# A fused attention and two-FFN kernel: another attention stage, its weight product in three rounded passes, the first q loads on ScalarE's queue

## The chip, the cores and the metric

The kernel runs on one core of one Trainium2 chip. The metric is the device time of one execution in microseconds (us), from three runs: 1117.5, 1117.67 and 1117.76, median 1117.67. Instruction times come from one profiled execution, which took 1117.52 us, with a span of 1115.7 us in the trace (1.82 us lie around the span).

## What is computed

```python
qn = q / (np.linalg.norm(q, axis=1, keepdims=True) + 1e-06)   # q, k, v: 6016 x 256, norms over the 6016 rows
kn = k / (np.linalg.norm(k, axis=1, keepdims=True) + 1e-06)
s = kn.T @ qn / tau                                           # 256 x 256
a = np.exp(s - s.max(-1, keepdims=True))
a /= a.sum(-1, keepdims=True) + 1e-09
x = v @ a
h = x @ w_in1;  x2 = (h - np.tanh(h)) @ w_out1                # d_model 256, d_ff 2048
h = x2 @ w_in2; g = np.where(h > 0, h, np.exp(np.minimum(h, 0)) - 1)
out = g @ w_out2
```

All of it is fp32. The kernel computes x @ w_in1 as v @ (a @ w_in1): it forms the 256 x 2048 product WF = a @ w_in1 once ("the weight product"), and v enters the first FFN directly.

## The kernel before

There is no scheduler: each engine's program is written out in order, and the engines wait for one another by counting semaphores. TensorE (PE), VectorE (DVE), ScalarE (ACT), GpSimd (POOL) and the DMA queue of SyncE (SP) each have one function.

**Attention stage (to 83 us).** q and k are read in 14 chunks of 1 to 4 "rows" (a row is 128 x 256, one token per partition; 47 rows in all) into a ring of six buffers each, `k_ring` and `q_ring`. SP issues every load; from the seventh chunk on it waits (L273, L274) until PE and ACT have done with the buffer. For each row PE does two fp32 score matmuls (`scores`, L349 to L354), one for each half m of the 256 rows of s; an fp32 matmul stands in the trace as two instructions. ACT squares each chunk (L527) into `k_sq` and `q_sq`, and DVE adds the squares up with a strided reduction over the chunk's rows and the running sum (L671); ACT may not square the next chunk before DVE has reduced the last one (L526). Before the last chunk PE waits for all sums (L369) and multiplies them with a column of ones to get the squared norms (L371). From there a chain runs over ACT (square root, L549), DVE (six small steps, L706 to L711, then a diagonal, L713), PE (spread over the partitions, L385), ACT (L558) and DVE (scale and row maximum, L719, L722) to ACT's exp (L554), the row sums and their reciprocals on DVE, the division of the probabilities (L728), PE's transposes (L360) and the copy `aT`. PE fills the chain with the score matmuls of m = 1 of the last two chunks, which it kept back (L381 to L391).

**Weight product (L397 to L407).** Eight pieces n of 128 x 512: `WF_ORDER` lists (g, m), column group and row half. Each is two fp32 matmuls, so four instructions in the trace (L403). ACT rounds each piece to fp32r (`wf_hi`, L532) and DVE forms the rest (`wf_lo`, L657 by `split_wf`); four PSUM banks take the eight pieces, so those of g = 2 and 3 wait for `wf_split`.

**The two FFN blocks (from 83 us to the end).** Every matmul there is three fp32r passes, hi*hi, lo*hi and hi*lo (L344 to L346), over 12 tiles of tokens and 16 units each. ACT and DVE form tanh or exp, round and split between. The first unit waits for `wf_split` and for v's split (L413, L417). The weights w_out1, w_in2 and w_out2 are split piece by piece beside the first tiles (`side_work`, L67).

Of the kernel before, what the change touches and what calls it, by code (L numbers as in the profile page):

```python
# [35 lines left out]
P = 128  # L36
# [14 lines left out]
CHUNKS = [1, 2, 2, 2] + [4] * 10  # L51
ROW0 = [sum(CHUNKS[:i]) for i in range(len(CHUNKS))]
CH = max(CHUNKS)
RING = 6
SUM_ROW = CH + 1 if len(CHUNKS) % 2 else 0
assert sum(CHUNKS) == ROWS

# [22 lines left out]
WF_ORDER = [(0, 0), (1, 0), (0, 1), (1, 1), (2, 0), (2, 1), (3, 0), (3, 1)]  # L80
# [7 lines left out]
def attention_ffn_kernel(nc, q, k, v, tau, w_in1, w_out1, w_in2, w_out2, out):  # L88
    ctx = ExitStack()
    with ctx:  # L90
# [26 lines left out]
        row_sum = sb("row_sum", [P, CC])  # L117


        with ExitStack() as early:  # L120
            k_ring = [sb(f"k_ring{i}", [P, CH, C], stack=early) for i in range(RING)]
            q_ring = [sb(f"q_ring{i}", [P, CH, C], stack=early) for i in range(RING)]

            k_sq, q_sq = sb("k_sq", [P, CH + 2, C], stack=early), sb("q_sq", [P, CH + 2, C], stack=early)
            prob = sb("prob", [P, CC, C], stack=early)

            rq_diag, rq = sb("rq_diag", [P, CC, P], stack=early), sb("rq", [P, C], stack=early)
        with ExitStack() as early:
            w_in2_raw = sb("w_in2_raw", [P, CC * F], stack=early)
# [18 lines left out]
        scores_ps, aT_ps, wf_ps = x2_ps, h2_ps, (h2_ps, out_ps)  # L148
# [5 lines left out]
        loaded_tau, loaded_v, loaded_w_in1 = sem("loaded_tau"), sem("loaded_v"), sem("loaded_w_in1")  # L154
# [10 lines left out]
        sum_guarded, prob_ready, prob_transposed = sem("sum_guarded"), sem("prob_ready"), sem("prob_transposed")  # L165
# [92 lines left out]
        def _(sp):  # L258
# [12 lines left out]
            for i, rows in enumerate(CHUNKS):  # L271
# [60 lines left out]
        def _(pool):  # L332
# [4 lines left out]
                                    base=0, pattern=[[-1, P]], channel_multiplier=1).then_inc(ident_ready, 1)  # L337


        @block.tensor  # L340
        def _(pe):
# [15 lines left out]
            def transpose_prob(m):  # L357
                pe.wait_ge(prob_ready, m + 1)
# [4 lines left out]
            for i in range(len(CHUNKS)):  # L363
                pe.wait_ge(loaded_k[i % RING], 16 * (i // RING + 1))
                pe.wait_ge(loaded_q[i % RING], 16 * (i // RING + 1))
                if i == len(CHUNKS) - 1:

                    pe.wait_ge(ones_ready, 1)
                    pe.wait_ge(summed, 2 * len(CHUNKS))  # L369
                    for col, (sq, m) in enumerate(((q_sq, 0), (q_sq, 1), (k_sq, 0), (k_sq, 1))):  # L370
                        last = nc.tensor.matmul(norms_ps[:, col:col + 1], sq[:, SUM_ROW, m * P:(m + 1) * P], ones[:, 0:1],  # L371
# [3 lines left out]
                if i < len(CHUNKS) - 2:  # L375
# [5 lines left out]
            scores(i - 1, 1, range(1))  # L381
            pe.wait_ge(rq_on_diagonal, CC)
            for m in range(CC):

                last = nc.tensor.matmul(rq_ps[:, m * P:(m + 1) * P], ones[:, :], rq_diag[:, m, :], start=m == 0, stop=True,  # L385
                                        skip_group_check=True)
            last.then_inc(rq_spread, 1)
# [464 lines left out]
```

## Time and profile before

| | |
|---|---|
| median of 3 runs | 1117.67 us |
| profiled execution, and its span | 1117.52 us, 1115.7 us |
| PE busy | 1091.5 us (98%) |
| DVE busy | 728.2 us (65%) |
| ACT busy | 532.9 us (48%) |
| POOL busy | 0.8 us (7 instructions) |
| HBM read, written | 26.87 MB, 6.16 MB |

Busy time is what an engine's instructions cover. The share of 98% is nearly all FFN; the change lies in the first 83 us, so that stretch has to be read by itself: who waits there, and for whom.

### The profile page before, as it was taken

How to read it: one execution, taken by the hardware profiler on the slowest of the kernel's cores; microseconds unless marked ns; L12 is line 12 of the kernel's file. 1: busy time of each engine (PE TensorE's matmuls, PEld its weight loads, DVE VectorE, ACT ScalarE, POOL GpSimd, SP SyncE). 2: the span in 40 equal slices, each digit the busy share in tenths (PEclk: the TensorE clock that was granted, in tenths of full speed). 3: DMA queues.
4: the chain of work that ended last, by engine and by line, in shares of the span. 5: the costliest groups of instructions: out<-in, count | busy, mean ns of one | idle time of the engine just before them, and what ended most of it. 6: DMA issues, size and time to landing. Idle time of an engine off the chain costs nothing.

```text
span 1115.7 us, 14119 instructions
## 1 busy us (share of the span) xinstructions
PE 1091.5 (98%) x4892; PEld 907.4 (81%) x4892; DVE 728.2 (65%) x1136; ACT 532.9 (48%) x889; POOL 0.8 (0%) x7
## 2 busy tenths in 40 slices
PE   8589999999999999999999999999999999999998
PEld 7458788888888888888888888888888888888898
DVE  7957766666666666666666576566665666666565
ACT  5446545544544544444444454454454454444443
POOL 0000000000000000000000000000000000000000
PEclk9889999999999999999999999999999999999999
DMA  9733001001011011011010010110110000000010
GB/s 351 261 95 88 7 1 20 10 10 19 1 20 19 1 19 19 0 19 19 0 19 12 7 19 0 19 19 0 19 19 0 14 13 6 0 3 17 1 20 15
DMA packets 105421, 33.42 MB, mean 30 GB/s; under 512 B 96816, under 2 KB 101552, under 8 KB 104880
## 3 DMA queue, kind: packets, MB, share of 16 engines
q1 hardware_dynamic: 105392, 33.04, 11.6%
q8 instruction: 17, 0.28, 0.1%
q14 instruction: 12, 0.10, 0.0%
HBM read 26.87 MB, written 6.16 MB: 30 GB/s over the span
## 4 chain that ended last, share of the span: by engine, by line
PE 93%; issue 4%; DVE 1%; ACT 1%; DMA 0%; SPq 0%; ACTq 0%; DVEq 0%
PE h_ps L344 15%; PE h_ps L346 15%; PE h_ps L345 15%; PE x_ps L344 8%; PE x_ps L345 8%; PE x_ps L346 8%; PE out_ps L344 8%; PE out_ps L345 8%; PE out_ps L346 8%; PE h_ps L403 1%; PE out_ps L403 1%; PE x_ps L352 0%; DVE q_sq L671 0%; DMA k_ring<-k_dram 0%; DVE g_lo L657 0%
## 5 line engine op out<-in xcount | busy, mean ns | idle before, releaser
L657 DVE TENSOR_TENSOR g_lo<-g,g_hi 128x512 fp32r<-128x512 f32 (+1 forms) x384 | 261.4, 681 | 225.1 <-ACT g_hi L598 116.6
L598 ACT ACTIVATE g_hi<-g 128x512 fp32r<-128x512 f32 (+1 forms) x192 | 119.5, 622 | 205.6 <-DVE g L766 205.2
L584 ACT ACTIVATE g_hi<-g 128x512 fp32r<-128x512 f32 (+1 forms) x192 | 119.7, 624 | 131.9 <-PE x_ps L346 70.4
L591 ACT ACTIVATE g<-h_ps 128x512 f32<-128x512 f32 (+1 forms) x192 | 113.1, 589 | 137.1 <-PE h_ps L346 136.2
L747 DVE TENSOR_TENSOR g<-h_ps,g 128x512 f32<-128x512 f32 (+1 forms) x192 | 129.6, 675 | 30.1 <-ACT g L577 29.9
L344 PE MATMUL h_ps<-vT_hi,wf_hi 128*128 128x512 f32 (+1 forms) x384 | 148.3, 386 | 0.0
L344 PE MATMUL x_ps<-g_hi,w_out_hi 128*128 128x512 f32 (+1 forms) x384 | 147.9, 385 | 0.2
L344 PE MATMUL h_ps<-x_hi,w_in_hi 128*128 128x512 f32 (+1 forms) x384 | 147.9, 385 | 0.1
L346 PE MATMUL h_ps<-x_hi,w_in_lo 128*128 128x512 f32 (+1 forms) x384 | 147.9, 385 | 0.0
L345 PE MATMUL h_ps<-x_lo,w_in_hi 128*128 128x512 f32 (+1 forms) x384 | 147.9, 385 | 0.0
L346 PE MATMUL h_ps<-vT_hi,wf_lo 128*128 128x512 f32 (+1 forms) x384 | 147.9, 385 | 0.0
L762 DVE TENSOR_SCALAR g<-g 128x512 f32<-128x512 f32 (+1 forms) x192 | 81.0, 422 | 102.3 <-ACT g L591 101.8
L345 PE MATMUL h_ps<-vT_lo,wf_hi 128*128 128x512 f32 (+1 forms) x384 | 147.8, 385 | 0.0
L345 PE MATMUL x_ps<-g_lo,w_out_hi 128*128 128x512 f32 (+1 forms) x384 | 147.7, 385 | 0.0
L346 PE MATMUL x_ps<-g_hi,w_out_lo 128*128 128x512 f32 (+1 forms) x384 | 147.7, 385 | 0.0
L577 ACT ACTIVATE g<-h_ps 128x512 f32<-128x512 f32 (+1 forms) x192 | 112.8, 587 | 54.3 <-PE h_ps L346 54.3
L346 PE MATMUL out_ps<-g_hi,w_out_lo 128*128 128x512 f32 x352 | 137.2, 390 | 0.0
L345 PE MATMUL out_ps<-g_lo,w_out_hi 128*128 128x512 f32 x352 | 137.1, 390 | 0.0
L344 PE MATMUL out_ps<-g_hi,w_out_hi 128*128 128x512 f32 x352 | 137.1, 389 | 0.0
L766 DVE TENSOR_TENSOR g<-h_ps,g 128x512 f32<-128x512 f32 (+1 forms) x192 | 130.6, 680 | 6.1
L344 PEld LDWEIGHTS x_ps<-g_hi,w_out_hi 128*128 128x128 f32 x384 | 72.1, 188 | 15.0 <-DVE g_lo L657 1.2
L344 PEld LDWEIGHTS h_ps<-vT_hi,wf_hi 128*128 128x128 f32 x384 | 72.1, 188 | 15.0 <-DVE g L747 0.5
(85 smaller groups left out, 1112.9 us busy)
## 6 DMA issues: line engine op xcount, KB each, us to landing
v_blocks<-v_dram SPq DMA_DIRECT2D x88, 64.0 KB, 2.2
out_dram<-out_sb SPq DMA_DIRECT2D x88, 64.0 KB, 1.8
k_ring<-k_dram SPq DMA_DIRECT2D x10, 512.0 KB, 8.4
q_ring<-q_dram SPq DMA_DIRECT2D x10, 512.0 KB, 9.3
stage_a<-moe_w_in_dram SPq DMA_DIRECT2D x1, 2048.0 KB, 13.0
stage_b<-moe_w_out_dram SPq DMA_DIRECT2D x1, 2048.0 KB, 8.5
w_in_raw<-moe_w_in_dram SPq DMA_DIRECT2D x1, 2048.0 KB, 9.4
stage_a<-moe_w_out_dram SPq DMA_DIRECT2D x1, 2048.0 KB, 8.4
```

Of the source, the lines that this page charges most:

```text
L344: nc.tensor.matmul(ps, w_hi, m_hi, start=start, stop=False, **kw)
L345: nc.tensor.matmul(ps, w_hi, m_lo, start=False, stop=False, **kw)
L346: return nc.tensor.matmul(ps, w_lo, m_hi, start=False, stop=stop, **kw)
L403: last = nc.tensor.matmul(wf_ps[g % 2][m][:, :], aT[:, d, m * P:(m + 1) * P], w_in1_sb[:, d, g * 512:(g + 1) * 512], start=d == 0, stop=d ...
L577: nc.scalar.activation(g1[i % 2][:, 0:n], h1_ps[i % 2][:, 0:n], ACT.Tanh).then_inc(tanh_ready, 1)
L584: nc.scalar.activation(g1_hi[i % 2][:, 0:n], g1[i % 2][:, 0:n], ACT.Copy).then_inc(g1_rounded, 1)
L591: nc.scalar.activation(g2[i % 2][:, 0:n], h2_ps[i % 2][:, 0:n], ACT.Exp).then_inc(exp2_ready, 1)
L598: nc.scalar.activation(g2_hi[i % 2][:, 0:n], g2[i % 2][:, 0:n], ACT.Copy).then_inc(g2_rounded, 1)
L657: return nc.vector.tensor_tensor(lo, x, hi.bitcast(F32), ALU.subtract)
L747: nc.vector.tensor_tensor(g1[i % 2][:, 0:n], h1_ps[i % 2][:, 0:n], g1[i % 2][:, 0:n], ALU.subtract).then_inc(g1_ready, 1)
L762: nc.vector.tensor_scalar(g2[i % 2][:, 0:n], g2[i % 2][:, 0:n], 1.0, -1.0, ALU.min, ALU.add).then_inc(elu_low, 1)
L766: nc.vector.tensor_tensor(g2[i % 2][:, 0:n], h2_ps[i % 2][:, 0:n], g2[i % 2][:, 0:n], ALU.max).then_inc(g2_ready, 1)
```

## The change

- The chunks are 1, 1, 2, 3, then nine of 4, then 2, 2 (15 of them).
- The k loads stay on SP's queue; the q loads of the first four chunks are issued by ACT, ahead of its other work. tau's load moves from behind the first chunk to behind the seventh.
- The squares of the first three chunks are written straight into a running sum of four rows (`k_acc`, `q_acc`); later ones are added to it by DVE as whole tiles with a plain two-input add, which writes as many elements as it reads from one input. The four rows are folded to two before the last chunk and to one at its end.
- PE holds back m = 1 of the last four chunks (TAIL = 4) in place of two, and the spreading of the norms stands after the first of them.
- w_in1 is loaded in four pieces. ACT rounds each to `w_in1_hi` (which lies where two of the ring buffers lay), three of them ahead of the square root and one behind it. POOL forms the rest `w_in1_lo` in place of `stage_a`, four subtractions of 128 x 1024.
- The probabilities are transposed without division; ACT and DVE round and split them (`aT_hi`, `aT_lo`), and the division comes in with the rounding of WF (`scale=inv_sum`).
- The weight product is three fp32r passes of two matmuls for each piece, in the order of all g for m = 0, then all for m = 1.

```diff
-CHUNKS = [1, 2, 2, 2] + [4] * 10
+CHUNKS = [1, 1, 2, 3] + [4] * 9 + [2, 2]
-WF_ORDER = [(0, 0), (1, 0), (0, 1), (1, 1), (2, 0), (2, 1), (3, 0), (3, 1)]
+WF_ORDER = [(0, 0), (1, 0), (2, 0), (3, 0), (0, 1), (1, 1), (2, 1), (3, 1)]
...
-        scores_ps, aT_ps, wf_ps = x2_ps, h2_ps, (h2_ps, out_ps)
+        scores_ps, aT_ps = x2_ps, h2_ps
+        wf_ps = out_ps + x2_ps + out_ps + h2_ps
...
@@ sync: only k here for the first Q_BESIDE = 4 chunks, tau after chunk RING = 6 @@
+                    if ring is k_ring or i >= Q_BESIDE:
-                if i == 0:
+                if i == RING:
+            for g in range(GROUPS):
+                sp.dma_start(stage_a[:, g * CC * 512:(g + 1) * CC * 512].rearrange("p (a f) -> p a f", a=CC),
+                             w_in1_rows[:, :, g * 512:(g + 1) * 512]).then_inc(loaded_w_in1[g], 16)
@@ gpsimd @@
+            for g in range(GROUPS):
+                pool.wait_ge(w_in1_rounded, g + 1)
+                nc.gpsimd.tensor_tensor(w_in1_lo[:, g, :, :], stage_a[...], w_in1_hi[:, g, :, :].bitcast(F32), ALU.subtract).then_inc(w_in1_split, 1)
@@ tensor @@
+            for i in range(LAST - TAIL + 1, LAST + 1):
+                if i == LAST - TAIL + 2:
+                    pe.wait_ge(rq_on_diagonal, CC)
+                    for m in range(CC):
+                        last = nc.tensor.matmul(rq_ps[:, m * P:(m + 1) * P], ones[:, :], rq_diag[:, m, :], ...)
+                    last.then_inc(rq_spread, 1)
+                last = scores(i, 1, range(CHUNKS[i]))
...
             for n, (g, m) in enumerate(WF_ORDER):
+                pe.wait_ge(aT_ready[m], 1)
+                pe.wait_ge(w_in1_rounded, g + 1)
+                if n in (4, 5):
+                    pe.wait_ge(wf_split, n - 3)
+                for d in range(CC):
+                    nc.tensor.matmul(wf_ps[n][:, :], aT_hi[:, d, rows], w_in1_hi[:, g, d, :], start=d == 0, stop=False)
+                pe.wait_ge(w_in1_split, g + 1)
+                for d in range(CC):
+                    nc.tensor.matmul(wf_ps[n][:, :], aT_hi[:, d, rows], w_in1_lo[:, g, d, :], start=False, stop=False)
+                pe.wait_ge(aT_split[m], 1)
+                for d in range(CC):
+                    last = nc.tensor.matmul(wf_ps[n][:, :], aT_lo[:, d, rows], w_in1_hi[:, g, d, :], start=False, stop=d == CC - 1)
@@ scalar @@
+            for i in range(Q_BESIDE):
+                act.dma_start(q_ring[i][:, 0:CHUNKS[i], :], q_rows[:, ROW0[i]:ROW0[i] + CHUNKS[i], :]).then_inc(loaded_q[i], 16)
...
-                    nc.scalar.activation(sq[:, first:first + rows, :], ring[i % RING][:, 0:rows, :], ACT.Square).then_inc(squared, 1)
+                    if i > DIRECT:
+                        act.wait_ge(summed, summed_through(i - 1, x))
+                    to = acc[:, ROW0[i]:ROW0[i] + rows, :] if i < DIRECT else sq[:, 0:rows, :]
+                    nc.scalar.activation(to, ring[i % RING][:, 0:rows, :], ACT.Square).then_inc(squared, 1)
+            def round_w_in1(g):
+                act.wait_ge(loaded_w_in1[g], 16)
+                if g == 0:
+                    act.wait_ge(chunk_multiplied, LAST - TAIL + 1)
+                nc.scalar.activation(w_in1_hi[:, g, :, :], stage_a[...], ACT.Copy).then_inc(w_in1_rounded, 1)
@@ vector @@
-                    nc.vector.tensor_reduce(sq[:, to, :], sq[:, a:b, :].rearrange("p r c -> p c r"), AX.X, ALU.add).then_inc(summed, 1)
+                    add_rows(x, rows, acc[:, 0:rows, :], sq[:, 0:rows, :]).then_inc(summed, 1)
```

On PE, behind the norm matmuls and up to the first piece of the weight product, before (`x_ps` rows are score matmuls, `rq_diag` the spreading of the norms, `prob` the transposes, `aT` the weight product):

```order
L371 MATMUL out_ps<-ones,k_sq 128x1 x2
L352 MATMUL x_ps<-q_ring,k_ring 128x256 x5
L385 MATMUL out_ps<-rq_diag,ones 128x128 [waits rq_on_diagonal]
L385 MATMUL out_ps<-rq_diag,ones 128x128
L352 MATMUL x_ps<-q_ring,k_ring 128x256 x6
L360 MATMUL h_ps<-ident,prob 128x128 [waits prob_ready]
L360 MATMUL h_ps<-ident,prob 128x128
L352 MATMUL x_ps<-q_ring,k_ring 128x256
L403 MATMUL h_ps<-stage_a,aT 128x512 [waits aT_ready0,loaded_w_in1]
L403 MATMUL h_ps<-stage_a,aT 128x512
```

Twelve score matmuls are left for this place, five, six and one, the last of them while the transposed probabilities are copied. The same place after:

```order
L383 MATMUL x_ps<-q_ring,k_ring 128x256 x6
L417 MATMUL out_ps<-rq_diag,ones 128x128 [waits rq_on_diagonal]
L417 MATMUL out_ps<-rq_diag,ones 128x128
L383 MATMUL x_ps<-q_ring,k_ring 128x256 x8
L391 MATMUL h_ps<-ident,prob 128x128 [waits exp_ready]
L391 MATMUL h_ps<-ident,prob 128x128
L431 MATMUL out_ps<-w_in_hi,aT_hi 128x512 [waits w_in1_rounded,aT_ready0]
L431 MATMUL out_ps<-w_in_hi,aT_hi 128x512
L434 MATMUL out_ps<-w_in_lo,aT_hi 128x512 [waits w_in1_split]
L434 MATMUL out_ps<-w_in_lo,aT_hi 128x512
L437 MATMUL out_ps<-w_in_hi,aT_lo 128x512 [waits aT_split0]
L437 MATMUL out_ps<-w_in_hi,aT_lo 128x512
```

Now there are fourteen, six and eight, and none beside the copy; each pass of a piece has a wait of its own.

On ACT, from the last square to exp, before (`root` are the norms, `rq` the spread ones):

```order
L527 ACTIVATE q_sq<-q_ring 128x1024 [waits summed,loaded_q1]
L547 ACT_TABLE_LOAD
L547 ACTIVATE table_warm<-ones 128x1
L549 ACTIVATE root<-out_ps 128x4 [waits norms_ready]
L550 ACT_TABLE_LOAD
L550 ACTIVATE table_warm<-ones 128x1
L558 ACTIVATE rq<-out_ps 128x256 [waits rq_spread]
L554 ACTIVATE prob,row_sum<-prob,neg_max 128x256 [waits max_ready]
```

Here the norms' root comes right behind the squares. After (`w_in_hi` is the rounded w_in1):

```order
L564 ACTIVATE q_sq<-q_ring 128x512 [waits summed,loaded_q2]
L590 ACTIVATE w_in_hi<-stage_a 128x1024 [waits chunk_multiplied,loaded_w_in1_0]
L590 ACTIVATE w_in_hi<-stage_a 128x1024 [waits loaded_w_in1_1]
L590 ACTIVATE w_in_hi<-stage_a 128x1024 [waits loaded_w_in1_2]
L596 ACTIVATE root<-out_ps 128x4 [waits norms_ready]
L597 ACT_TABLE_LOAD
L597 ACTIVATE table_warm<-ones 128x1
L590 ACTIVATE w_in_hi<-stage_a 128x1024 [waits loaded_w_in1_3]
L611 ACTIVATE rq<-out_ps 128x256 [waits rq_spread]
L602 ACTIVATE prob,row_sum<-prob,neg_max 128x256 [waits max_ready]
```

Three roundings of w_in1 now stand ahead of the square root and one ahead of the copy of the spread norms; the first table load has moved from behind the squares to the start of ACT's program, behind its four q loads.

## Rows read from the trace of the kernel before

**Rows 1.** Three stretches: each engine's busy us (instructions), PE's clock, DMA share, GB/s.

```profile
43.50:58.40 14.90, 0.00 (x0) 0.01 (x1) 14.84 (x8) 6.99 (x8) 0.00 (x0) 0.65 0.49 149
58.40:69.30 10.90, 10.45 (x38) 8.51 (x38) 3.27 (x15) 3.03 (x7) 0.00 (x0) 0.69 0.00 1
...
83.00:1116.00 1033.00, 1028.69 (x4658) 859.79 (x4656) 662.70 (x1075) 494.21 (x837) 0.00 (x0) 1.00 0.07 13
```

**Rows 2.** Waits from 40 to 112 us: waiter, releaser, total us, times, longest.

```profile
PE out_ps L371 <- DVE q_sq L671: 15.1, 1, 15.1
```

**Rows 3.** Timeline, the start: start us, us, instruction [idle before <-releaser].

```profile
0.75 0.38 SPq L276 DMA_DIRECT2D k_ring<-k_dram  x1
1.19 0.42 SPq L276 DMA_DIRECT2D q_ring<-q_dram  x1
...
2.93 1.28 ACT L527 ACT_TABLE_LOAD   x1 [2.93 <-DMA k_ring<-k_dram]
...
3.51 2.05 PE L352 MATMUL x_ps<-q_ring,k_ring 128*128 128x256 f32 x4 [3.51 <-DMA q_ring<-q_dram]
...
6.71 36.63 PE L352 MATMUL x_ps<-q_ring,k_ring 128*128 128x256 f32 x160 [1.15 <-DMA q_ring<-q_dram]
```

**Rows 4.** Timeline, SP's issues: each waits for PE to finish a 4-row chunk.

```profile
17.47 0.33 SPq L276 DMA_DIRECT2D k_ring<-k_dram  x1
...
20.92 0.33 SPq L276 DMA_DIRECT2D k_ring<-k_dram  x1
```

**Rows 5.** Groups by shape: busy us, mean ns | idle before.

```profile
L671 DVE TENSOR_REDUCE k_sq<-k_sq 128x256 f32<-128x1280 f32 x10 | 23.8, 2381 | 0.2 <-ACT k_sq L527 0.2
L527 ACT ACTIVATE k_sq<-k_ring 128x1024 f32<-128x1024 f32 x10 | 10.6, 1058 | 11.7 <-DVE k_sq L671 11.7
L657 DVE TENSOR_TENSOR g_lo<-g,g_hi 128x512 fp32r<-128x512 f32 x352 | 243.6, 692 | 214.3 <-ACT g_hi L598 115.2 <-ACT g_hi L584 96.8
...
L657 DVE TENSOR_TENSOR g_lo<-g,g_hi 128x384 fp32r<-128x384 f32 x32 | 17.8, 557 | 10.8 <-ACT g_hi L584 8.9 <-ACT g_hi L598 1.3
```

**Rows 6.** The stretch in which PE's clock rises again.

```profile
65.00:66.00 1.00, 1.00 (x7) 0.92 (x7) 0.07 (x1) 0.39 (x1) 0.00 (x0) 0.96 0.00 0
```

**Rows 7.** Timeline from the norm matmuls to the FFN.

```profile
58.42 0.99 PE L371 MATMUL out_ps<-ones,q_sq 128*128 128x1 f32 x4 [15.08 <-DVE q_sq L671]
...
60.12 4.61 PE L352 MATMUL x_ps<-q_ring,k_ring 128*128 128x256 f32 x10
60.30 0.17 ACT L549 ACTIVATE root<-out_ps 128x4 f32<-128x4 f32 x1 [3.82 <-PE out_ps L371]
...
61.81 0.48 DVE L713 TENSOR_SCALAR rq_diag<-ident,inv_norm 128x128 f32<-128x128 f32 x2
...
65.44 0.39 ACT L558 ACTIVATE rq<-out_ps 128x256 f32<-128x256 f32 x1 [3.46 <-PE out_ps L385]
...
66.90 0.51 ACT L554 ACTIVATE prob<-prob,neg_max 128x256 f32<-128x256 f32 x1 [1.07 <-DVE neg_max L722]
...
68.33 0.44 PE L360 MATMUL h_ps<-ident,prob 128*128 128x128 f32 x2 [0.33 <-DVE prob L728]
...
69.33 1.96 PE L403 MATMUL h_ps<-stage_a,aT 128*128 128x512 f32 x4
...
82.96 0.79 PE L344 MATMUL h_ps<-vT_hi,wf_hi 128*128 128x512 f32 x1
...
83.59 0.39 PE L345 MATMUL h_ps<-vT_lo,wf_hi 128*128 128x512 f32 x1
...
83.82 0.40 PE L346 MATMUL h_ps<-vT_hi,wf_lo 128*128 128x512 f32 x1
```

**Rows 8.** The costliest group on GpSimd.

```profile
L336 POOL TENSOR_SCALAR_AFFINE_SELECT ident<-ident 128x128 f32<-128x128 f32 x1 | 0.3, 292 | 0.2 <-POOL ident L334 0.2
```

**Rows 9.** The stretch of steady loading, columns as in Rows 1.

```profile
10.00:40.00 30.00, 30.00 (x140) 26.37 (x139) 29.76 (x15) 14.53 (x15) 0.00 (x0) 1.00 1.03 406
```

**Rows 10.** w_in1's load: KB, us from issue to landing.

```profile
stage_a<-moe_w_in_dram SPq DMA_DIRECT2D x1, 2048.0 KB, 13.0
```

More of the change, by code:

```diff
@@ L54 @@
 RING = 6
-SUM_ROW = CH + 1 if len(CHUNKS) % 2 else 0
-assert sum(CHUNKS) == ROWS
+DIRECT = 3
+Q_BESIDE = 4
+TAIL = 4
+LAST = len(CHUNKS) - 1
+FREED_FIRST = [i % RING for i in (LAST - TAIL - 1, LAST - TAIL)]
+assert sum(CHUNKS) == ROWS and sum(CHUNKS[:DIRECT]) == CH and CHUNKS[LAST] == 2
 BLOCK = 32
@@ L78, with summed_through @@
 SPLIT_ORDER = ["w_out1", "w_in2", "w_out2"]
-WF_ORDER = [(0, 0), (1, 0), (0, 1), (1, 1), (2, 0), (2, 1), (3, 0), (3, 1)]
+WF_ORDER = [(0, 0), (1, 0), (2, 0), (3, 0), (0, 1), (1, 1), (2, 1), (3, 1)]
+def summed_through(i, x):
+    return 2 * (i - DIRECT) + x + 1 + (2 if i == LAST else 0)
+SUMMED_FOLD = [summed_through(LAST - 1, 1) + x + 1 for x in range(2)]
+SUMMED_ALL = summed_through(LAST, 1) + 2
 def pieces_split(name, piece):
@@ L374, in _ @@
                 last = scores(i, 0, range(CHUNKS[i]))
-                if i < len(CHUNKS) - 2:
+                if i <= LAST - TAIL:
                     scores(i, 1, range(CHUNKS[i])).then_inc(chunk_multiplied, 1)
             last.then_inc(scores_ready, 1)
[L381 to L386, printed above, removed]
@@ L387, in _ @@
[L387 to L389 removed]
+            for i in range(LAST - TAIL + 1, LAST + 1):
+                if i == LAST - TAIL + 2:
+                    pe.wait_ge(rq_on_diagonal, CC)
+                    for m in range(CC):
+                        last = nc.tensor.matmul(rq_ps[:, m * P:(m + 1) * P], ones[:, :], rq_diag[:, m, :], start=m == 0, stop=True,
+                                                skip_group_check=True)
+                    last.then_inc(rq_spread, 1)
+                last = scores(i, 1, range(CHUNKS[i]))
@@ L722, in _, with split_aT @@
                 nc.vector.tensor_reduce(neg_max[:, m:m + 1], prob[:, m, :], AX.X, ALU.max, negate=True).then_inc(max_ready, 1)
+            def split_aT(m):
+                dve.wait_ge(aT_ready[m], 1)
+                rows = slice(m * P, (m + 1) * P)
+                minus(aT_lo[:, :, rows], aT_ps[m][:, 0:C].rearrange("p (d c) -> p d c", d=CC), aT_hi[:, :, rows]).then_inc(aT_split[m], 1)
+            split_aT(0)
+            for m in range(CC):
                 dve.wait_ge(exp_ready, m + 1)
```

133 lines of the change are left out of this document (76 added, 57 removed).

## The prediction

> **What bounds the kernel now.** I read the page first, for the shares (PE 98% busy), then the stretches, the waits, and the timeline of the first 83 us. Behind 83 us PE is busy for 1028.7 of 1033 us at the full clock [rows 1]: this part is the FFN, the change leaves it alone, and it is only shifted by whatever the first 83 us lose or gain. Ahead of it PE stands still once, from 43.3 to 58.4 us, and the waits name DVE's last sum of squares, 15.1 us [rows 2]. DVE is busy for all of that stretch while ACT is half idle: its reduction takes 2381 ns for a chunk of q or k, ACT's square 1058 ns [rows 5]. So the first stage is bound by DVE's strided reductions, not by loads or PE. The idleness costs twice: the mean clock is 0.65 in the idle stretch and 0.69 in the one behind it [rows 1], that is, PE sits at the lower of its two levels (1.2 GHz of 2.4) and works there until about 65 us [rows 6]. Last comes the weight product, from 69.33 to 82.96 us [rows 7].
>
> The change should therefore be read as a new path of PE from its first matmul to its first FFN matmul, now at 82.96 us. I build that path, then test each wait in it.
>
> **1. Start.** k is issued at 0.75 and q at 1.19, and PE starts at 3.51 on q [rows 3]. With q issued by ACT at the time of k, PE starts 0.5 us earlier, at about 3.0. tau's load goes from behind the first chunk, which takes one issue of 0.4 us off SP's queue there. ACT pays four issues of some 0.4 us and the table load (1.28 us, [rows 3]) before its first square, so it squares from about 4.2 us, as before. In the trace before, PE had to wait again until 6.71 us for the second chunk. Now that chunk has one row, lands about 0.5 us behind the first, and I expect PE to run on.
>
> **2. Clock at the start.** The 160 instructions from 6.71 on take 36.6 us [rows 3], but at the pace of [rows 4], 3.45 us for 16 instructions, 0.216 us each, they would take 34.6. The rest, 2 us, is work at half the rate: at 0.43 us each until about 10.3 us, 3.6 us behind the start of unbroken work. The second sample is longer: work from 58.4, risen at 65.0 [rows 6, 7], 6.6 us. The new stretch starts from 3.0 unbroken, so the clock rises between 6.6 and 9.6. I take the first, as it is the same stream of matmuls from the same start; the other costs 3 us at half rate, 1.5 us.
>
> **3. To the norms.** 160 score instructions stand ahead of the norm matmuls (35 rows for both halves, 10 and 2 more chunks' rows for one: 140 + 20). 8.4 are done by 6.6 us, 151.6 x 0.216 = 32.8, so PE is there at 39.4 us.
>
> Are the sums there? A two-input fp32 subtraction takes 692 ns at 512 columns and 557 at 384 [rows 5]: 1.05 ns a column, so 1.23 us at 1024. A chunk costs ACT 2 x 1.06, DVE 2 x 1.23 = 2.5 us, PE 3.45. The loads run at 406 GB/s [rows 9], 2.6 us for a chunk's 1.05 MB. The 12.3 MB of q and k end near 33 us, DVE's last adds and folds (four of 0.69 us, two of 0.4, and what it lags, 1 to 2 us) near 37.5. That is 2 us ahead of PE; the 15.1 us wait goes to zero, and so does the idleness that lowered the clock.
>
> **4. Norms to the product.** The eight norm instructions took 1.70 us at the low level [rows 7], 0.85 now: 40.2. Six score matmuls, twelve instructions: 42.8. The chain needs 2.17 us from the end of the norms to the end of the diagonal (60.12 to 62.29, [rows 7]): 42.4, so it is hidden with 0.4 us to spare, if ACT is free at 40.2. It rounds three pieces of w_in1 first, 1.06 us each, from 35.2 (PE done with chunk 10) or from their landing: 38.4. Then root, table load, fourth rounding end at 43.1. Spreading: four instructions of half the columns, 0.43: 43.2. Eight score matmuls: 46.7. exp was ready 1.97 us behind the start of the rq copy (65.44 to 67.41 [rows 7]), so at 45.4, hidden; the row sum, its reciprocal and the division are off the path. Transposes to the product took 1.0 us (68.33 to 69.33); one score matmul that used to fill it is gone, but the time is the copy's: 47.7.
>
> **5. The product.** Before, 32 fp32 instructions, 13.6 us [rows 7]. After, 8 pieces x 6 fp32r matmuls, at 0.23 us (83.59 to 83.82): 11.04, and the second pair of transposes 0.27. It ends at 59.0. aT_lo is ready at 48.5, wanted at 48.6; wf_split(0), wanted at 53.6, comes near 51.7. For such near misses I add 0.4: the FFN starts at 59.4.
>
> **GpSimd's price.** No row shows a subtraction there. From [rows 8], 292 ns for 128 columns with overhead, eight times that is 2.3 us for 1024; the lower bound is nothing seen from outside (it is hidden). Pieces are rounded at 36.2, 37.3, 38.4 and 43.1, so at 2.3 us the rests come at 38.5, 40.8, 43.1 and 45.4. They are wanted at 48.1, 49.9, 51.3 and 52.7: even at 4 us each nothing waits.
>
> **Sum.** 82.96 - 59.4 = 23.6 us. On the profiled execution, 1117.52 - 23.6 = **1094.0 us** (that execution lies 0.15 below the median, which I neglect). By parts: 15.1 the wait; 3.9 PE's earlier arrival at the norms (39.4 in place of 43.3: the start, the idle gap and half-rate work that go, and two score matmuls fewer ahead of them); 2.6 from the norms to the product (10.9 us before, 8.3 now, for the clock); the rest, 1.9 to 2.0, the product. What becomes late next is nothing in the stage but PE itself; w_in2's load, issued on the last score matmul, and v's arrive 20 us earlier with everything else.
>
> **Rivals.**
>
> *A, GpSimd and VectorE hinder each other.* Rows 8's engine has been silent in this kernel, so no row speaks against it. The mechanism: while a GpSimd subtraction runs, VectorE's two-input adds and its small norm steps wait for its end. The subtractions run from 36.2 to 43.1, over the last adds (to 37.5) and the norm chain (40.2 to 42.4). With 2.3 us for one, a VectorE step that meets a subtraction waits up to that. If one is met, in a chain with 0.4 us of cover, it is 2 us, 1096; if all three are passed first, the sums' last 1.5 us follow at 43.1, PE waits from 39.4 to 44.6, 5.2 us, and the time is 1099. I price it at 1097.5.
> The Trainium skill has this as a rule ("SBUF — State Buffer", section "SBUF: two separate sides"): the port pair that the two engines share is an exclusive lock for a whole instruction, and a VectorE operation with two SBUF inputs is among those that block. No run here has shown it yet. Its "GPSIMD Engine Reference" (section "Elementwise — side-by-side cycle accounting") has 4497 ns for a 2048-column fp32 add; half of that, an estimate, is 2.2 us, near my bound from Rows 8, and would leave the sum as it is.
>
> *B, ACT gets to the root late.* w_in1 landed 13.0 us after its issue at 29.0 [rows 10], at 42.0. If its third piece lands then, root comes at 43.1 in place of 40.2, the diagonal at 45.3, and PE stands from 42.8: 2.5 us, 1096.5. Against it: 14.4 MB at 406 GB/s end near 38 us. The same price holds if the adds are 1.4 us rather than 1.23, or the loads lag: PE then waits 1 to 3 us for the sums.
>
> *C, slower than before.* GpSimd's subtraction is so slow that it bounds the product. Piece 4 is wanted at 52.7; the gain of 23.6 is used up once its rest comes at 76.3, so at (76.3 - 36.2) / 4 = 10 us each, over four times my upper row. At 11 us the time is 1094 + 28 = 1122 with the clock's fall left out.
>
> *D, the 15 us do not go*, because DVE's pace is set by something else than the strided read: with adds of 2.38 us the stage would keep its end near 57, and little more than the product's 2 us and something of the start would be won, 1114. The subtractions at 692 ns for 512 columns speak against it.
>
> **How the numbers follow.** Forecast 64%, A 18%, B 13%, C 2%, D 3%. The forecast's own range is 1092.4 to 1096: below, if the waits of 0.4 and the 1.0 us of handover shrink; above, the late clock (1.5). The range reaches into A: 1092.2 to 1098.5. Within 0.2% (2.2 us, what a measurement of this kernel can tell) of 1117.67 no case ends; faster by more takes all but C and an unforeseen 1%.
>
> **What would show it.** Right: no PE wait for a DVE sum at the norms, which start at 39 to 40; PE's clock at 1.00 from 10 us on; first FFN matmul at 59 to 60 us; 48 product matmuls, 0.23 us apart. Wrong: norm matmuls released by DVE behind a POOL subtraction (A); a root behind a w_in1 rounding that waited for its DMA (B); product matmuls waiting for POOL (C); sums ending beyond 50 us (D).

## The result: a fifth of the gain that was forecast

The changed kernel takes 1113.11 us (median of 7 runs, 1112.48 to 1115.09), against 1117.55 for the kernel before, timed beside it (7 runs, 1116.53 to 1117.76). The ratio is 0.9966, 95% interval 0.9954 to 0.9978 (here and below, ratios are to the kernel before, timed beside each version). So it is faster, by 4.4 us, where 23.6 were forecast. The profiled execution took 1112.82 us.

The page of the changed kernel, its first part:

```profile
PE 1097.3 (99%) x4908; PEld 909.4 (82%) x4908; DVE 708.2 (64%) x1135; ACT 536.6 (48%) x895; POOL 10.9 (1%) x11
```

PE is busier than before, 1097.3 us against 1091.5, though the change shortens PE's work. That is the first sign that the loss isn't only in waits.

Stretches of the changed kernel, columns as in [rows 1]:

```profile
40.00:46.00 6.00, 2.11 (x10) 1.52 (x8) 6.00 (x5) 2.48 (x3) 5.56 (x3) 0.94 0.69 140
46.00:52.00 6.00, 5.87 (x18) 5.09 (x19) 1.70 (x10) 2.61 (x4) 3.47 (x2) 0.50 1.01 326
52.00:53.00 1.00, 1.00 (x8) 0.90 (x7) 0.00 (x0) 0.00 (x0) 1.00 (x1) 0.93 0.62 197
68.83:1107.50 1038.67, 1037.79 (x4656) 859.55 (x4655) 662.34 (x1074) 493.90 (x838) 0.00 (x0) 1.00 0.07 13
```

PE's idleness of 15 us is down to about 4, between 40 and 46, and its clock is at the lower level for the six us behind it. The last row is the FFN: 4656 instructions from its first matmul to the last start, 1038.67 us. The same stretch before, from 82.96 to PE's last start at 1112.23, is 1029.27 us (the row of it in [rows 1] has 1028.7 us of PE work for 4658 instructions). The FFN, which neither the diff nor PE's order of instructions touches, became 9.4 us longer.

The start of the changed kernel, timeline:

```profile
0.75 1.86 ACTq L554 DMA_DIRECT2D q_ring<-q_dram  x4
0.75 2.29 SPq L301 DMA_DIRECT2D k_ring<-k_dram  x5
...
3.83 3.75 PE L383 MATMUL x_ps<-q_ring,k_ring 128*128 128x256 f32 x8 [3.83 <-DMA q_ring<-q_dram]
...
8.07 0.63 ACT L564 ACTIVATE k_acc<-k_ring 128x512 f32<-128x512 f32 x1 [2.71 <-DMA k_ring<-k_dram]
...
8.61 1.97 PE L383 MATMUL x_ps<-q_ring,k_ring 128*128 128x256 f32 x8 [1.03 <-DMA q_ring<-q_dram]
...
10.79 0.45 PE L383 MATMUL x_ps<-q_ring,k_ring 128*128 128x256 f32 x1 [0.22 <-DMA q_ring<-q_dram]
```

Both first loads now leave at 0.75, and from issue to landing they take 2.8 us (k) and 2.9 us (q): k lands at 3.5 and q at 3.7. Before, k took less than 2.2 (issued at 0.75, ACT released by it at 2.93, [rows 3]). PE starts 0.3 us later than before, and waits again for the third chunk.

From the last adds to the first FFN matmul, timeline by engine (DVE, POOL, ACT, then PE):

```profile
40.32 0.69 DVE L716 TENSOR_TENSOR q_acc<-q_acc,q_sq 128x512 f32<-128x512 f32 x1
40.92 2.58 DVE L716 TENSOR_TENSOR k_acc<-k_acc 128x256 f32<-128x256 f32 x1
43.43 2.56 DVE L716 TENSOR_TENSOR q_acc<-q_acc 128x256 f32<-128x256 f32 x1
...
49.52 0.48 DVE L778 TENSOR_SCALAR rq_diag<-ident,inv_norm 128x128 f32<-128x128 f32 x2
...
40.44 7.74 POOL L367 TENSOR_TENSOR w_in_lo<-stage_a,w_in_hi 128x1024 fp32r<-128x1024 f32 x3 [38.83 <-ACT w_in_hi L590]
50.71 2.35 POOL L367 TENSOR_TENSOR w_in_lo<-stage_a,w_in_hi 128x1024 fp32r<-128x1024 f32 x1 [2.53 <-ACT w_in_hi L590]
...
48.00 0.17 ACT L596 ACTIVATE root<-out_ps 128x4 f32<-128x4 f32 x1 [4.67 <-PE out_ps L402]
...
46.13 0.98 PE L402 MATMUL out_ps<-ones,q_acc 128*128 128x1 f32 x4 [4.02 <-DVE q_acc L716]
...
57.38 0.74 PE L431 MATMUL out_ps<-w_in_hi,aT_hi 128*128 128x512 f32 x2 [0.47 <-ACT aT_hi L607]
...
68.83 0.39 PE L375 MATMUL h_ps<-vT_hi,wf_hi 128*128 128x512 f32 x1
```

Read it from the PE row of 46.13 upwards. PE came to the norm matmuls at 42.1 (46.13 less 4.02) and waited for DVE's last fold. A fold adds 256 columns and takes 0.41 us (runs below), but these two took 2.58 and 2.56, right after an add of 512 columns that took 0.69. What changed between these rows is POOL: its first subtraction began at 40.44.

And three stretches of the FFN, each as long in both kernels, PE alone; first the kernel before, then the changed one:

```profile
83.00:121.00 38.00, 37.97 (x167) 1.00 0.27 69
178.00:558.00 380.00, 380.00 (x1677) 1.00 0.07 12
1002.23:1102.23 100.00, 99.93 (x541) 1.00 0.06 11
```

```profile
69.00:107.00 38.00, 37.94 (x167) 1.00 0.26 69
164.00:544.00 380.00, 380.00 (x1657) 1.00 0.08 12
997.50:1097.50 100.00, 99.87 (x545) 1.00 0.07 11
```

In the first tile, where only the first block runs, 167 matmuls in 38 us in both. In the middle, where the two blocks take turns, 1677 before and 1657 after in 380 us, with PE never idle and the clock at 1.00: 1.2% slower. In the last 100 us, 541 and 545, so a little faster. For the first 65 of them the first block's last tile, whose matmuls have 384 columns, takes turns with the second block; then the second block is alone. "Spacing" below is the mean distance of FFN matmul starts within groups, in the middle part: 0.2268 us before, 0.2295 after. That part has some 3800 matmuls (863 us / 0.2268), which at 0.0027 more each is 10.3 us; measured from the second block's first matmul to the first block's last tile it is 10.5 (873.5 us against 863.0). The rest gives back 1.1: 0.4 at the start (mostly the gap behind the very first matmul, 0.23 us in place of 0.63) and 0.7 beside the first block's last tile (73.6 us against 74.3). With the second block alone, 44.5 us in both, nothing changes.

### The profile page after: what moved, and what is told of

Read it like the earlier page. It is cut to its first block, busy times and chain, and to the rows that moved or that the text cites. A ratio compares the mean times of both kernels' runs of the same rounds, so it can differ in the third digit from the quotient of the medians.

```text
span 1111.0 us, 14174 instructions
## 1 busy us (share of the span) xinstructions
PE 1097.3 (99%) x4908; PEld 909.4 (82%) x4908; DVE 708.2 (64%) x1135; ACT 536.6 (48%) x895; POOL 10.9 (1%) x11
## 4 chain that ended last, share of the span: by engine, by line
PE 95%; DMA 2%; DVE 2%; ACT 1%; issue 0%; ACTq 0%; SPq 0%
PE h_ps L375 16%; PE h_ps L377 15%; PE h_ps L376 15%; PE x_ps L377 8%; PE x_ps L375 8%; PE out_ps L377 8%; PE out_ps L375 8%; PE x_ps L376 8%; PE out_ps L376 8%; PE x_ps L383 2%; DMA q_ring<-q_dram 2%; DVE q_acc L716 0%; DVE k_acc L716 0%; DVE g_lo L710 0%; PE out_ps L431 0%
## 5 line engine op out<-in xcount | busy, mean ns | idle before, releaser
L376 PEld LDWEIGHTS h_ps<-vT_lo,wf_hi 128*128 128x128 f32 x384 | 72.1, 188 | 15.8
## 6 DMA issues: line engine op xcount, KB each, us to landing
k_ring<-k_dram SPq DMA_DIRECT2D x9, 512.0 KB, 10.5
```

The lines of the kernel that those rows point to most:

```text
L376: nc.tensor.matmul(ps, w_hi, m_lo, start=False, stop=False, **kw)
```

## The theories

For the FFN: the diff adds `aT_lo` (2048 bytes of each partition) and `inv_sum` (a 32-byte slot) ahead of the second block's tiles (w_out2, w_in2, x2, g2, out_sb), so these begin at byte 132512 of a partition in place of 130432. The first block's tiles stay, from byte 16512. *Theory P (placement)*: matmul spacing depends on where these tiles lie relative to the first block's. *Rival Q*: something of the new stage changes the FFN's course, such as a different phase between PE and the other engines, or GpSimd's program.

For the norms: *theory L*, GpSimd's subtraction holds up a VectorE add with two inputs in SBUF, the on-chip memory in which all tiles but the PSUM ones lie (rival A of the prediction). *Rival S*: the folds are slow because the sums come late or because of the loads of w_in1.

For the start: *theory T*, two queues at once make the first loads land later. *Rival*: the loads are no later, PE's start only varies.

## Experiments on the placement of the FFN's tiles

**32 more bytes in the kernel before, and nothing else.** An unused tile behind `row_sum`:

```diff
+        shift = sb("shift", [P, CC])   # 32 bytes: second block from 130464
```

> The kernel before, with one unused tile of 32 bytes per partition added ahead of the second block's tiles, nothing else. Placement theory: FFN matmuls slow down to 0.2295 us from the second tile on, 1117.5 becomes about 1127. Rival: stays 1117.5.

1127.1 us (1126.83 to 1127.51), ratio 1.0085, interval 1.0068 to 1.0102: 9.6 us slower than before, for 32 bytes that nobody reads. The middle of the FFN, in the view used above:

```profile
178.00:558.00 380.00, 380.00 (x1658) 1.00 0.08 12
```

1658 matmuls, as in the changed kernel (1657). The spacing is 0.2295. No instruction was added or moved, so rival Q isn't needed to explain the 9.4 us.

**The changed kernel with the FFN's tiles back at the addresses of before.**

```diff
-        aT_hi, aT_lo = sb("aT_hi", [P, CC, C], F32R), sb("aT_lo", [P, CC, C], F32R)
-        row_sum, inv_sum = sb("row_sum", [P, CC]), sb("inv_sum", [P, CC])
+        aT_hi = sb("aT_hi", [P, CC, C], F32R)
+        sums = sb("row_sum", [P, 2 * CC])
+        row_sum, inv_sum = sums[:, 0:CC], sums[:, CC:2 * CC]
...
+            aT_lo = sb("aT_lo", [P, CC, C], F32R, stack=early)   # among the stage's tiles, where out_sb lies later
```

> The changed kernel with its new small tiles put elsewhere (the reciprocal sums beside the row sums in one tile, the rest of the probabilities in memory that the second block takes over later), so that every FFN tile lies at exactly its address from before the change. Placement theory: FFN matmul spacing 0.2268 us, FFN stretch back to that of the kernel before, time 1113.1 - 9.4 = 1103.5 to 1104. Rival (something else in the new attention stage slows the FFN down): stays near 1113.

1102.91 us (1101.81 to 1105.41), ratio 0.9879, interval 0.9862 to 0.9895: 10.2 us faster than the changed kernel. Its FFN takes 1028.56 us, spacing 0.2267:

```profile
163.00:543.00 380.00, 380.00 (x1678) 1.00 0.07 12
```

With the run before, this shows theory P from both sides: the loss appears without the change and goes with the change kept.

**Which property of the address?** First I thought of 64-byte alignment: in the changed kernel, `inv_sum` with 16 columns, second block from 132544.

```diff
-        row_sum, inv_sum = sb("row_sum", [P, CC]), sb("inv_sum", [P, CC])
+        row_sum, inv_sum = sb("row_sum", [P, CC]), sb("inv_sum", [P, 16])
```

> The changed kernel with 32 bytes of padding ahead of the second FFN block's tiles, so that they start at a multiple of 64 bytes per partition again, as before the change (the small new tile for the reciprocal sums had shifted them by 32). Placement theory: the spacing of FFN matmuls goes from 0.2295 back to 0.2267 us, the stretch from the first FFN matmul to the end from 1042.2 to about 1033 us, the time from 1113.1 to about 1104. Rival (the spacing comes from the way in which the engines fall into step, or from the new attention stage's state): stays within 2 us of 1113.

1109.95 us (1108.48 to 1112.26), ratio 0.9928, interval 0.9911 to 0.9944; the FFN takes 1037.02 us, spacing 0.2291. A miss: only 1.6 of the FFN's 9.4 us come back, so 64-byte alignment is not what counts. (The median gains 3.2; the rest lies ahead of the FFN, where the executions differ, as the section on the norms shows.) The same in the kernel before, with 64 bytes added (`shift` of 16 columns, second block from 130496):

> The kernel before with 64 bytes of padding ahead of the second block's tiles: they start at a multiple of 64 but not of 128. If 128 bytes count: slower than before, 1120 to 1127 (the 64-byte variant of the changed kernel gained 3 of 9 us). If 64 bytes were enough: 1117.5.

1125.94 us (1125.45 to 1126.38), ratio 1.0076, interval 1.0059 to 1.0092; FFN 1037.51 us, spacing 0.2291, the same spacing as the version above. Then 128-byte alignment, in the changed kernel (`inv_sum` with 32 columns, from 132608):

> The changed kernel with padding so that the second block's tiles start at a multiple of 128 bytes, 2176 bytes behind their old place. If what counts is the start modulo 128 bytes: spacing 0.2268, time 1103.5 to 1104, as with the old addresses. If it is the exact place (distance to the first block's tiles): in between or as changed, 1108 to 1113.

1106.3 us (1106.02 to 1107.8), ratio 0.9905, interval 0.9888 to 0.9921; FFN 1032.27 us, spacing 0.2277. Two thirds are back, not all, which neither of the two outcomes expected had. Most of what is left lies where PE passes from one block's matmuls to the other's, 0.2325 us on average there against 0.2270 before; within a block the spacing is 0.2273, against 0.2269.

**The second block's activations alone moved by 32 bytes**, in the kernel before: the unused tile ahead of `x2_hi`, behind the block's weights.

```diff
+        shift = sb("shift", [P, CC])   # ahead of x2_hi: weights stay, x2 and g2 move
```

> The kernel before with 32 bytes of padding behind the second block's weights, so that only its activation tiles (x2, g2, out) are shifted by 32, and weights stay. If it is the moving operand or the tiles that ScalarE and VectorE write: about 1127, as with both shifted. If it is the weights that TensorE loads: 1117.5. A split of the 9.6 us would say that both do.

1136.28 us (1136.15 to 1136.55), ratio 1.0169, interval 1.0152 to 1.0186; FFN 1048.60 us, spacing 0.2317 in the middle:

```profile
178.00:558.00 380.00, 380.00 (x1641) 1.00 0.08 12
```

The FFN loses 19.3 us, twice the 9.7 that moving the whole block cost, and more than any of the outcomes expected. The two versions differ only in where the second block's weights lie, and there this one has the weights at their old place. This suggests that the place of what is multiplied relative to its weights counts as well; a third version, with the weights alone moved, would have told. Here too the loss lies where the blocks take turns: from the first block's last matmul to the end it is 44.57 us against 44.50 before.

**Relative or absolute?** The kernel before with the 32 bytes ahead of `wf_hi`, the first tile of the first block: both blocks move together.

> The kernel before with an unused 32-byte tile ahead of the first block's first tile, so that every tile of the FFN, of both blocks, moves up by 32 bytes and their places relative to each other stay. If only relative places count: spacing 0.2268 us, body 1029.3 us, 1117.5 us as before. If each tile's own alignment counts: slower, as with the 32 bytes ahead of the second block alone (spacing 0.2295, 1127 us) or more, as the first block's tiles are then moved too.

1117.52 us (10 runs, 1116.77 to 1118.12), ratio 1.0001, interval 0.9992 to 1.0011; FFN 1029.24 us:

```profile
178.00:558.00 380.00, 380.00 (x1677) 1.00 0.07 12
```

The same 1677 as before. Every FFN tile lies on another address and nothing changed: what counts is relative. The last placement run gives the second block a new address with the old remainder to the first, modulo 256: `inv_sum` with 64 columns in the changed kernel, from 132736 (116224 bytes, 454 x 256, behind the first block; before it was 113920, 445 x 256).

> The changed kernel with inv_sum grown to 64 columns, so that the tiles of the FFN's second block begin at byte 132736 of a partition: neither the address of before (130432) nor that of the change (132512), but with the same remainder to the first block's tiles (which begin at 16512) modulo 256 bytes as before had. If that remainder sets how far apart the matmuls of both blocks start, the spacing is 0.2268 us and the body 1028.5 to 1029.5 us, so about 1103 us. If another property of the placement counts (a larger modulus, or the address itself), the spacing stays between that of the 128-byte version (0.2277, body 1032.3, 1106 us) and that of the change (0.2295, body 1038.7, 1113 us).

1102.67 us (1102.15 to 1105.21), ratio 0.9873, interval 0.9857 to 0.989; FFN 1028.98 us:

```profile
164.00:544.00 380.00, 380.00 (x1678) 1.00 0.07 12
```

All of it is back. The runs together, by the second block's place behind the first, modulo 256 bytes:

| remainder | kernels | spacing, middle, us | FFN, us |
|---|---|---|---|
| 0 | before; both moved; changed, addresses of before; changed, 132736 | 0.2267 to 0.2268 | 1028.6 to 1029.3 |
| 32 | changed; before + 32 | 0.2295, 0.2295 | 1038.7, 1039.0 |
| 64 | changed, 132544; before + 64 | 0.2291, 0.2291 | 1037.0, 1037.5 |
| 128 | changed, 132608 | 0.2277 | 1032.3 |

Kernels with two quite different attention stages fall on the same spacing when the remainder is the same. What the table does not show is the mechanism: which accesses meet (the loads of weights, the operands that stream in, or what the other engines read and write) was not taken apart. The traces give two hints. The first block slows down in the middle of its own matmuls too: where a second pass (`vT_lo`, `wf_hi`) stands between other passes of that block, the third (`vT_hi`, `wf_lo`) starts 0.2266 us behind it before and 0.2354 in the changed kernel (means of 153 and 151 places). PE reads only tiles of the first block there, and these did not move, so the pair of tiles that PE reads is not enough to explain it. And the loss needs both blocks: it is absent while one block is alone. Beside the first block's last tile the sign turns, in every run alike: 74.3 us at remainder 0, 74.2 at 128, 73.8 at 64 and 73.6 at 32. Why is open.

## Experiments on the norms, GpSimd and the start

**The subtractions later.** One wait ahead of GpSimd's loop, on the seventh step of the norm chain:

```diff
+            pool.wait_ge(norm_step_done, 7)
             for g in range(GROUPS):
```

> The changed kernel with GpSimd's four subtractions held back until VectorE's norm steps are over. Theory that the two engines hinder each other: VectorE's last two adds of 256 columns take 0.4 us each in place of 2.6, the norm matmuls start at about 42 us in place of 46.1, PE's clock does not fall, first FFN matmul at 61 to 63 us in place of 68.8, time 1105 to 1108; some later VectorE step with an SBUF input may now wait for a subtraction instead. Rival (the adds were late for another reason, as a slow small add): they stay at 2.6 us, time unchanged at 1113.

1105.32 us (1104.6 to 1106.82), ratio 0.9889, interval 0.9872 to 0.9905: 7.8 us faster than the changed kernel. Timeline of DVE, POOL and PE:

```profile
39.38 0.68 DVE L717 TENSOR_TENSOR q_acc<-q_acc,q_sq 128x512 f32<-128x512 f32 x1
39.98 0.42 DVE L717 TENSOR_TENSOR k_acc<-k_acc 128x256 f32<-128x256 f32 x1
40.31 0.41 DVE L717 TENSOR_TENSOR q_acc<-q_acc 128x256 f32<-128x256 f32 x1
...
46.26 9.38 POOL L368 TENSOR_TENSOR w_in_lo<-stage_a,w_in_hi 128x1024 fp32r<-128x1024 f32 x4 [44.64 <-DVE rk L781]
...
43.05 0.50 PE L403 MATMUL out_ps<-ones,q_acc 128*128 128x1 f32 x4
...
51.29 0.73 PE L432 MATMUL out_ps<-w_in_hi,aT_hi 128*128 128x512 f32 x2 [0.47 <-ACT aT_hi L608]
...
62.74 0.39 PE L376 MATMUL h_ps<-vT_hi,wf_hi 128*128 128x512 f32 x1
```

The folds take 0.42 and 0.41, the norms start at 43.05 without a wait, the clock never falls, and the FFN starts at 62.74 in place of 68.83. The FFN itself is 1038.63 us long, as in the changed kernel, since its tiles weren't moved: the two losses are separate. Theory L holds, and it fits in detail. A subtraction takes 9.38 / 4 = 2.34 us when nothing is in its way; three in the changed kernel took 7.74, which is 3 x 2.34 and 0.72 more, about the two folds. So the two engines seem to have taken turns, one whole instruction each. The Trainium skill has it so ("SBUF — State Buffer", section "SBUF: two separate sides": the pair of ports is locked for a whole instruction), and the trace agrees, 2.58 us for a fold of 0.41. From 46.26 to 55.6 POOL was again busy beside DVE; there DVE's steps with one input in PSUM kept their length (0.75 us for `wf_lo`, 0.41 for `aT_lo`), and the product had no wait for POOL.

What is held up depends on where the subtractions fall. In the profiled executions of two padded versions above, which have the same attention stage, the folds were through before the first subtraction had an effect (0.42 us each), and the norm chain was hit instead. From the version with 128-byte alignment:

```profile
40.25 9.55 POOL L367 TENSOR_TENSOR w_in_lo<-stage_a,w_in_hi 128x1024 fp32r<-128x1024 f32 x4 [38.63 <-ACT w_in_hi L590]
...
43.33 1.90 DVE L771 TENSOR_SCALAR inv_norm<-root 128x4 f32<-128x4 f32 x1 [2.59 <-ACT root L596]
...
45.67 1.85 DVE L774 TENSOR_TENSOR root<-root,inv_norm 128x4 f32<-128x4 f32 x1
47.56 2.27 DVE L775 TENSOR_SCALAR root<-root 128x4 f32<-128x4 f32 x1
...
50.61 1.22 PE L417 MATMUL out_ps<-rq_diag,ones 128*128 128x128 f32 x4 [5.79 <-DVE rq_diag L778]
```

These three steps took 0.17, 0.16 and 0.17 us in the changed kernel's own trace. Two of them have a single SBUF input, so two inputs are not the condition for every instruction. The reciprocal between them kept its 0.18. PE came to the norms at 41.18 without a wait, stood still for 5.79 us for the diagonal, and started the FFN at 68.99, no sooner than the changed kernel. In the version with `inv_sum` of 16 columns the same steps took 1.36, 1.86 and 2.27 us, PE waited 4.38, and the FFN started at 69.95. In all six traces with the early subtractions PE waited for VectorE, for the folds or for the diagonal, 3.3 to 5.8 us.

**All q loads on SyncE's queue**, which is also the test of the start:

```diff
-Q_BESIDE = 4
+Q_BESIDE = 0
```

> The changed kernel with all q loads on the sync engine's queue again. If the second queue saves issue time at the start: PE starts 0.4 us later and the second chunk later, time 0 to 1 us more. If instead the two queues side by side delay the small chunks (the third chunk landed 6.4 to 6.8 us after its issue): PE's gap from 7.6 to 8.6 us shrinks, norms 0 to 2 us earlier, time 0 to 2 us less.

1112.25 us (1111.15 to 1112.52), ratio 0.9949, interval 0.9933 to 0.9966. Its start:

```profile
0.75 0.39 SPq L301 DMA_DIRECT2D k_ring<-k_dram  x1
1.20 0.42 SPq L301 DMA_DIRECT2D q_ring<-q_dram  x1
...
2.92 0.42 ACT L564 ACTIVATE k_acc<-k_ring 128x256 f32<-128x256 f32 x1 [0.68 <-DMA k_ring<-k_dram]
...
3.52 3.75 PE L383 MATMUL x_ps<-q_ring,k_ring 128*128 128x256 f32 x8 [3.52 <-DMA q_ring<-q_dram]
...
7.59 2.06 PE L383 MATMUL x_ps<-q_ring,k_ring 128*128 128x256 f32 x8 [0.32 <-DMA q_ring<-q_dram]
```

The first k lands 2.2 us behind its issue, as before, and PE starts at 3.52, as before. The third chunk comes about 1 us sooner than with two queues. Theory T is seen in every trace: in the seven with two queues the first k landed 2.6 to 2.8 us behind its issue, in the seven with one queue 2.1 to 2.2. But in time it is nothing much: the interval overlaps that of the changed kernel, and a later trace with all loads on one queue started PE at 3.97, its first q having landed late. The Trainium skill says that issuing from several engines saves only the time of the issuing sequencer ("DMA: Bandwidth & Descriptors", section "Issuing engines are not separate DMA queues"); here, with q issued 0.45 us sooner, not even that was seen.

**The product in fp32 in the new stage.** FFN tiles at the addresses of before, and in place of the three passes two fp32 matmuls per piece on `stage_a` and an unsplit `aT`; no subtraction, no rounding of w_in1:

```diff
-                nc.tensor.matmul(..., aT_hi[:, d, rows], w_in1_hi[:, g, d, :], ...)   # and two more passes
+                last = nc.tensor.matmul(wf_ps[n][:, :], aT[:, d, rows], w_in1_sb[:, d, :], start=d == 0, stop=d == CC - 1)
```

> The changed kernel with the FFN's tiles at the addresses of before and the weight product computed in two fp32 matmuls per piece straight from the loaded w_in1, as the kernel before did: no subtraction on GpSimd, no rounding of w_in1 on ScalarE, no split of aT. The rest of the new attention stage stays. With no GpSimd work, VectorE's last folds should take 0.4 us each, the norms be done at 42 to 43 us instead of 46, and the clock stay up; the product should take 13.5 to 13.9 us (before 13.6) instead of 11.45. First FFN matmul at 64.5 to 65.5 us against 67.95 with the three passes, 1099 to 1100 us against 1102.9. If the folds are slow for a reason other than GpSimd, norms still come at 46 and the time is 1105 or more.

1099.62 us (1098.24 to 1099.97), ratio 0.9837, interval 0.982 to 0.9853. Timeline:

```profile
40.28 0.41 DVE L706 TENSOR_TENSOR k_acc<-k_acc 128x256 f32<-128x256 f32 x1
40.62 0.41 DVE L706 TENSOR_TENSOR q_acc<-q_acc 128x256 f32<-128x256 f32 x1
...
43.47 0.50 PE L400 MATMUL out_ps<-ones,q_acc 128*128 128x1 f32 x4
...
51.71 1.99 PE L430 MATMUL out_ps<-stage_a,aT 128*128 128x512 f32 x4 [0.47 <-ACT aT L597]
...
65.37 0.80 PE L373 MATMUL h_ps<-vT_hi,wf_hi 128*128 128x512 f32 x1
```

The same loads of w_in1 and the same sums, but no work on GpSimd, and the folds are 0.41 us: rival S falls. The product takes 13.66 us (51.71 to 65.37). With the same placement the three passes as they were built stand at 1102.91, so the three-pass product, worth 2.2 us on PE (11.45 against 13.66), cost 3.3 us on balance. In the traces what it cost is the wait for the folds, 3.33 us at these addresses, and the fall of the clock behind it.

**The three remedies together:** addresses of before, subtractions late, q on SyncE's queue.

> The changed kernel with three edits together: the FFN's tiles at the addresses of before (alone 1102.9 us against 1113.1), the GpSimd subtractions behind the seventh step of the norm chain (alone 1105.3 us), the first q loads back in SyncE's queue (alone about 0.9 us). If the three are independent, as their places in the trace are (FFN body, folds, start), the gains add: first FFN matmul at 61.5 to 62.5 us, body 1028.5 to 1029.3 us, 1094 to 1096 us in all. If the subtractions, now later, were to make the product late, TensorE would show a wait on them and the time would be 1097 or more.

1095.97 us (1095.68 to 1099.13), ratio 0.9808, interval 0.9791 to 0.9824: 21.4 us faster than the kernel before, and 17 faster than the change. It is the best version. Its FFN took 1028.98 us. The profiled execution was the slowest of its four (1099.13), with the first FFN matmul at 64.85, later than I expected; its rows tell why:

```profile
11.05 31.32 PE L386 MATMUL x_ps<-q_ring,k_ring 128*128 128x256 f32 x144 [1.04 <-DMA q_ring<-q_dram]
43.60 0.58 PE L405 MATMUL out_ps<-ones,q_acc 128*128 128x1 f32 x4 [1.23 <-DVE q_acc L719]
...
46.88 9.35 POOL L370 TENSOR_TENSOR w_in_lo<-stage_a,w_in_hi 128x1024 fp32r<-128x1024 f32 x4 [45.25 <-DVE rk L783]
```

The early loads came late in that execution (PE's second start at 11.05, behind a wait for q), and the sums were 1.23 us behind PE although no fold was slow (0.42 us each); a later q chunk had landed 2.8 us behind its k, where 1.3 is usual. The stage has hardly any slack between loads, squares, adds and PE, and where it runs out PE waits and its clock falls for some us. By its FFN and the 3.2 us to the median, the median execution should start the FFN near 61.7; that is an estimate.

## Why the prediction was wrong

The forecast was 1094.0, the profiled execution 1112.82, 18.8 us more. By its own steps:

- **The sum: "the FFN ... the change leaves it alone, it is only shifted". Wrong, +9.4 us.** The largest error, and the step that had no working. The instructions are indeed the same, but 2080 bytes of new tiles moved the second block's tiles, and the spacing of the matmuls rose from 0.2268 to 0.2295. The runs at remainder 0 and the 32 bytes in the kernel before show it.
- **Step 3, "39.4 at the norms" and "the 15.1 us wait goes to zero". Wrong, +6.7 us** (norms at 46.13). Of these, 4.0 are the wait for the folds, which is rival A as described, at its longer branch (priced there at 5.2 us with the fall of the clock left out). The other 2.7 are PE coming at 42.1. The adds themselves were sized well: 1.23 us for 1024 columns, as in the trace.
- **Steps 1 and 2, the start. Wrong, and the source of those 2.7 us.** PE started at 3.83, not 3.0, as k and q landed 2.8 and 2.9 us after their issue; the second chunk was there, as expected, but the third wasn't, and PE waited for 1.03 and 0.22 us. The clock rose between the two bounds given, 6.6 and 9.6 us: eight instructions took 3.75 us up to 7.58, and 1.97 us from 8.61 on. From there the pace was the 0.216 us of the forecast. (A slip on the way: 2 us lost at half rate mean some 4.1 us of it, not 3.6, which is worth 0.25 us in the forecast.)
- **The margin in step 3, "2 us ahead of PE". Wrong.** The loads of q and k were to end near 33 us; the last landed at 37.3, and from 20.8 us on ACT waited for a load before nearly every square. Without POOL's interference the sums would have been ready at about 41.7 (40.92 and two folds), 0.4 us ahead of PE's 42.1, not 2. In the best version's trace this margin was gone. ACT's first rounding of w_in1, behind the last squares, began at 39.3 and not at 35.2. So the subtractions began at 40.44 in place of 36.2, and met the folds instead of the last adds.
- **Step 4, norms to the product: 8.3 forecast, 11.25 measured, +2.95.** The lengths of the chain's steps held, but the 4 us of idleness cost the clock: 0.50 from 46 to 52 us. Root came right behind the norms, yet rival B's condition was there: w_in1's third piece landed at 42.3, not near 38, and its rounding ended at 43.3. Only the longer wait for the folds hid it; in the trace of the 128-byte version, without that wait, root came 0.9 us behind the norms. With the wait removed the stretch is 8.24 us (43.05 to 51.29).
- **Step 5, the product: 11.3 for its matmuls and 0.4 for near misses, 11.45 measured.** Right, as was the hidden price of GpSimd: 2.34 us for a subtraction where 2.3 was estimated, and no product matmul waited for it. What was mis-sized was what the subtraction does to others.

The sum of these is 9.4 + 6.7 + 2.95 - 0.25 = 18.8. Rivals C and D didn't occur. A was priced at 1097.5 with 18%, its longer branch at 1099; from there 13.8 us are missing: 9.4 in the FFN, 2.7 from the late start, and some 1.7 that are mostly the fall of the clock, less the 1.2 by which the wait was shorter than priced. No case held the 9.4, because all of them shared the untested sentence on the FFN.

## What to carry to other kernels

Compare the addresses of the tiles in the steady loop before and after a change, as well as the instructions: in a loop bound by PE, 32 bytes ahead of one of its two blocks cost 1% here, and padding to the old remainder modulo 256 gave it back. When work is given to GpSimd, list VectorE's instructions in the stretch where it will run, those with two SBUF inputs and small ones with one as well (the norm steps here), and start it behind the last one that PE waits for. And an idle engine's "free" hand-off of work is to be judged by its neighbours: the three passes cost 3.3 us as built, and with the subtractions moved by one wait they are 3.7 ahead of the fp32 product (1095.97 against 1099.62, the first with all q loads on one queue as well).

## What the runs showed of the hardware

- The matmul spacing at full clock, with PE never idle, depends on the relative SBUF addresses of the tiles: 0.2268, 0.2277, 0.2291 and 0.2295 us for remainders of 0, 128, 64 and 32 bytes between two blocks' tiles, and 0.2317 with a shift inside one block. Moving all by 32 bytes changes nothing. The effect was seen only while the two blocks take turns, and with 384 columns in one of them it went the other way (73.6 us in place of 74.3). The Trainium skill says of the engines' ports that PE never waits on anyone ("SBUF — State Buffer", section "SBUF: two separate sides"). These runs don't show who, if anyone, PE waited for, but the measurement decides that its pace is not free of where the data lies.
- GpSimd's 128 x 1024 fp32 subtraction takes 2.34 us. Beside it a VectorE add of two SBUF inputs took 2.58 us in place of 0.41, and small norm steps of 4 columns took 1.36 to 2.27 in place of 0.17: an add of two SBUF inputs and two TENSOR_SCALAR with one. VectorE's steps with one input in PSUM, and a reciprocal of 4 columns (0.18), ran beside it at their usual length.
- Two queues issuing at the same time: the first k landed 2.6 to 2.8 us after its issue, 2.1 to 2.2 with one queue.
